# Attention by units: where the rows turned back are put, and what the value product waits for

## The diff under test

The rows of a unit are turned back into spare columns (288 to 433) of the second half of a score buffer, just ahead of the scores that go into that buffer: ahead of tile 7 those of unit 0, ahead of tiles 0, 2, 4 and 5 of the next pair those of units 1 to 4. VectorE takes the rows after it has taken that tile's maximum. `pvo` holds value products alone, and a value product waits for the copy of the one before (`s_o`), not for its rows (`s_x`). `o_sb` is used in turn. The last unit's product is made in the next pair's tile step 1 instead of 2, and copied at step 2 instead of 3. Scores wait also for the rows taken from their buffer.

```diff
-        O_COLS, X_COLS = slice(0, P), slice(2 * P, 2 * P + 2 * XW)
+        X_COLS = slice(HALF, HALF + 2 * XW)
+        BACK = {7: 0, 0: 1, 2: 2, 4: 3, 5: 4}
...
         @block.tensor
+            def rows_back(hp, u, par, out):
+                pe.wait_ge(s_o, hp * NU + u + 1)
+                pe.matmul(out, o_sb[:, (par + u) % 2, :],
+                          id_wg[:, bass.ds(hp % PPB, 1), :, :].rearrange("p k h w -> p (k h w)"),
+                          start=True, stop=True).then_inc(s_back, 1)
+            def back_beside(hp, i, par):
+                u = BACK[i]
+                if i == 7:
+                    rows_back(hp, u, par, scores[:, (par + i) % 2, 1, X_COLS])
+                elif not isinstance(hp, int) or hp > 0:
+                    rows_back(hp - 1, u, 1 - par, scores[:, (par + i) % 2, 1, X_COLS])
+            def buffer_free(hp, i):
+                ge(pe, s_negm, hp * NT + i - 1)
+                if i in (0, 2, 4, 6, 7):
+                    units = {0: 1, 2: 2, 4: 3, 6: 4, 7: 5}[i]
+                    if not isinstance(hp, int) or hp > 0:
+                        pe.wait_ge(s_x, (hp - 1) * NU + units)
             def score_tile(hp, i, par):
-                n = hp * NT + i
-                ge(pe, s_negm, n - 1)
+                buffer_free(hp, i)
...
+                if i in BACK:
+                    back_beside(hp, i, par)
...
             def value_product(hp, u, par, out):
                 if out is pvo:
-                    ge(pe, s_x, hp * NU + u)
+                    ge(pe, s_o, hp * NU + u)
...
                 for i in range(NT):
-                    if has_prev and i == 3:
-                        rows_back(hp - 1, NU - 1, o_sb[:, 0, :], pvo[:, X_COLS])
                     if i + 2 < NT:
                         score_tile(hp, i + 2, par)
...
-                    if has_prev and i == 1:
-                        rows_back(hp - 1, NU - 2, o_sb[:, 0, :], pvo[:, X_COLS])
-                    if i in (4, 6, 8):
-                        rows_back(hp, i // 2 - 2, o_sb[:, 0, :], pvo[:, X_COLS])
                     if has_prev and i == 0:
                         value_product(hp - 1, NU - 2, 1 - par, pvo)
-                    if has_prev and i == 2:
+                    if has_prev and i == 1:
                         value_product(hp - 1, NU - 1, 1 - par, pvo)
...
         @block.scalar
                     if has_prev and i == 1:
-                        take_product(hp - 1, NU - 2, 0, pvo)
-                    if has_prev and i == 3:
-                        take_product(hp - 1, NU - 1, 0, pvo)
+                        take_product(hp - 1, NU - 2, 1 - par, pvo)
+                    if has_prev and i == 2:
+                        take_product(hp - 1, NU - 1, 1 - par, pvo)
...
         @block.vector
                 for i in range(NT):
                     if i < NT - 1:
                         maxima(hp, i + 1, par)
-                    elif has_prep:
-                        maxima(hp + 1, 0, 1 - par)
-                    if has_prev and i == 3:
-                        take_rows(hp - 1, NU - 1, 1 - par, pvo[:, X_COLS])
+                        if i + 1 in BACK:
+                            rows_beside(hp, i + 1, par)
+                    else:
+                        if has_prep:
+                            maxima(hp + 1, 0, 1 - par)
+                        rows_beside(hp + 1, 0, 1 - par)
                     mask(hp, i, par)
...
-                    if has_prev and i == 1:
-                        take_rows(hp - 1, NU - 2, 1 - par, pvo[:, X_COLS])
                     if i in (2, 4, 6, 8):
                         inverse(hp, i // 2 - 1, par)
-                    if i in (4, 6, 8):
-                        take_rows(hp, i // 2 - 2, par, pvo[:, X_COLS])
                     for use in PREP:
                         if has_prep and i == SLOT[use] + 1:
                             low(hp + 1, use, 1 - par, bankx)
```

More of the change, by code:

```diff
@@ L334, in build @@
         K_TAIL, Q_TAIL = slice(0, TAIL), slice(P, P + TAIL)
-        O_COLS, X_COLS = slice(0, P), slice(2 * P, 2 * P + 2 * XW)
+        X_COLS = slice(HALF, HALF + 2 * XW)
+        assert HALF + 2 * XW <= BANK
+        BACK = {7: 0, 0: 1, 2: 2, 4: 3, 5: 4}
         A_ROWS, B_ROWS = slice(0, DH), slice(DH, P)
@@ L388, in blocks @@
             body(NB - 1, (NB - 1) % 2, False)
-        last_o, last_x = scores[:, 0, 0, :], scores[:, 0, 1, :]
+        last_o = scores[:, 0, 0, :]
         hidden_banks = [scores[:, 1, 0, :], scores[:, 1, 1, :]]
@@ L712, in score_tile @@
                         pe.wait_ge(s_dup[1], (hp // 2 + 1) * 32)
+                if i in BACK:
+                    if isinstance(hp, int) and hp == 0 and i == 7:
+                        pe.wait_ge(s_small, 80)
+                    back_beside(hp, i, par)
                 buf = (par + i) % 2
@@ L761, in value_product @@
                 mm.then_inc(s_pv, 1)
[L763 to L767, removed]
             def prepare(hp, use, par, bank):
@@ L791, in last_step @@
                 value_product(hp - 1, NU - 2, 1 - par, pvo)
-                pe.wait_ge(s_negm, HP * NT)
+                rows_back(hp - 1, NU - 3, 1 - par, scores[:, 0, 1, X_COLS])
                 value_product(hp - 1, NU - 1, 1 - par, last_o)
-                rows_back(hp - 1, NU - 2, o_sb[:, 0, :], pvo[:, X_COLS])
-                rows_back(hp - 1, NU - 1, o_sb[:, 1, 0:TAIL], last_x[0:TAIL, 0:2 * XW])
+                rows_back(hp - 1, NU - 2, 1 - par, scores[:, 1, 1, X_COLS])
+                rows_back(hp - 1, NU - 1, 1 - par, scores[:, 1, 0, X_COLS])
             def step(hp, par, has_tiles, has_prev, has_prep):
@@ L806, in step @@
                         score_tile(hp + 1, i + 2 - NT, 1 - par)
+                    elif i == NT - 2:
+                        buffer_free(hp + 1, 0)
+                        back_beside(hp + 1, 0, 1 - par)
+                    else:
+                        pe.wait_ge(s_negm, HP * NT)
+                        pe.wait_ge(s_x, HP * NU - 3)
                     if has_prev or i > 0:
                         transpose_tile(*back(hp, i, par, 1))
-                    if has_prev and i == 1:
-                        rows_back(hp - 1, NU - 2, o_sb[:, 0, :], pvo[:, X_COLS])
-                    if i in (4, 6, 8):
-                        if not has_prev and i == 4:
-                            pe.wait_ge(s_small, 80)
-                        rows_back(hp, i // 2 - 2, o_sb[:, 0, :], pvo[:, X_COLS])
                     if has_prev and i == 0:
                         value_product(hp - 1, NU - 2, 1 - par, pvo)
-                    if has_prev and i == 2:
+                    if has_prev and i == 1:
                         value_product(hp - 1, NU - 1, 1 - par, pvo)
@@ L994, in take_transposes, with take_product @@
                 act.copy(to, weights_out[:, 0:(NJ if ends else NJ - 1) * P].rearrange("p (c q) -> p c q", q=P)).then_inc(s_pt, 1)
-            def take_product(hp, u, at, out):
+            def take_product(hp, u, par, out):
                 g, wide = hp * NU + u, TAIL if u == NU - 1 else P
                 act.wait_ge(s_pv, g + 1)
-                act.copy(o_sb[:, at, 0:wide], out[:, 0:wide]).then_inc(s_o, 1)
+                ge(act, s_back, g - 1)
+                act.copy(o_sb[:, (par + u) % 2, 0:wide], out[:, 0:wide]).then_inc(s_o, 1)
             HEADS = [(A_ROWS, slice(0, BODY), slice(BODY, S)), (B_ROWS, slice(BODY_B, BODY_B + BODY), slice(TAIL_B, BODY_B))]
@@ L1033, in step @@
                     take_transposes(hp - 1, MIX, 1 - par)
-                    take_product(hp - 1, NU - 2, 0, pvo)
-                    return take_product(hp - 1, NU - 1, 1, last_o)
+                    take_product(hp - 1, NU - 2, 1 - par, pvo)
+                    return take_product(hp - 1, NU - 1, 1 - par, last_o)
                 for i in range(NT):
                     if has_prev and i == 1:
-                        take_product(hp - 1, NU - 2, 0, pvo)
-                    if has_prev and i == 3:
-                        take_product(hp - 1, NU - 1, 0, pvo)
+                        take_product(hp - 1, NU - 2, 1 - par, pvo)
+                    if has_prev and i == 2:
+                        take_product(hp - 1, NU - 1, 1 - par, pvo)
                     if i in (4, 6, 8):
-                        take_product(hp, i // 2 - 2, 0, pvo)
+                        take_product(hp, i // 2 - 2, par, pvo)
                     if i < NT - 1:
@@ L1236, in step, with rows_beside @@
                     inverse(hp - 1, NU - 1, 1 - par)
-                    take_rows(hp - 1, NU - 2, 1 - par, pvo[:, X_COLS])
+                    take_rows(hp - 1, NU - 3, 1 - par, scores[:, 0, 1, X_COLS])
+                    take_rows(hp - 1, NU - 2, 1 - par, scores[:, 1, 1, X_COLS])
                     last_logits(P, slice(0, NJ - 1), hp * NU - 1, hp * 2 - 1)
-                    take_rows(hp - 1, NU - 1, 1 - par, last_x[:, 0:2 * XW])
+                    take_rows(hp - 1, NU - 1, 1 - par, scores[:, 1, 0, X_COLS])
```

(6 more changed lines are left out.)

## What the kernel has to compute

```python
scores = scale * np.matmul(q, k.transpose(0, 1, 3, 2))
thresh = np.max(scores, axis=-1, keepdims=True) - tau
scores = np.where(scores >= thresh, scores, -1000000000.0)
scores = scores - np.max(scores, axis=-1, keepdims=True)
attn = np.exp(scores)
attn = attn / (np.sum(attn, axis=-1, keepdims=True) + 1e-09)
return np.matmul(attn, v).astype(np.float32)
...
logits = np.einsum('bsd,de->bse', x, w_gate)   # x: attention's rows
local_gate = 1.0 / (1.0 + np.exp(-np.einsum('bsd,de->bse', x, w_local).squeeze(-1)))
```

## The kernel as it stood

| | before |
|---|---|
| median of 3 runs | 1176.67 us |
| the profiled execution: its own time, its span | 1177.51 us, 1175.7 us |
| TensorE matmul / VectorE / ScalarE / GpSimd busy | 91% / 44% / 33% / 40% |
| 150 to 250 us (attention): TensorE, VectorE, ScalarE, GpSimd busy | 83.85, 73.69, 63.20, 53.94 us of 100 |
| the same: granted TensorE clock, DMA share | 0.93, 0.26 |
| 490 to 510 us (experts): TensorE busy, granted clock | 20.00 of 20 us, 1.00 |
| VectorE, a tile's maximum (L1166), mean | 749 ns |
| VectorE, a tile's mask (L1175), mean | 820 ns |
| TensorE's idle time before rows turned back (L766), all 158 | 46.8 us, most of it for ScalarE's copy L1000 |

### One profiled run, no edit

How to read it: one execution, slowest core, us unless ns; L and a number is a source line. 1 busy time by engine, 2 the same in 40 slices (tenths; PEclk the granted TensorE clock), 3 DMA queues, 4 the chain that set the end, 5 groups by cost and what they waited for, 6 DMA issues and landing times.

```text
span 1175.7 us, 21158 instructions
## 1 busy us (share of the span) xinstructions
PE 1072.3 (91%) x6850; PEld 931.6 (79%) x6851; DVE 519.5 (44%) x1314; ACT 387.6 (33%) x726; POOL 466.1 (40%) x572
## 2 busy tenths in 40 slices
PE   6788788888877949999999999999999999999996
PEld 5677677777766837888888888798989989898995
DVE  7677776777777772223232233361322313131110
ACT  6556665666666641112111122230111102021110
POOL 4455554533333419488769996020101010010000
PEclk9889998998999868999999999999999999999999
DMA  8222222232222507946554645000101000010000
GB/s 220 57 61 50 50 56 55 66 73 52 50 50 60 175 23 235 356 148 198 177 180 155 218 145 177 28 28 18 37 9 46 1 29 26 18 36 9 18 1 27
DMA packets 111522, 100.36 MB, mean 85 GB/s; under 512 B 81728, under 2 KB 81728, under 8 KB 110976
## 3 DMA queue, kind: packets, MB, share of 16 engines
q1 hardware_dynamic: 98496, 71.01, 20.4%
q0 software_dynamic: 4880, 16.00, 4.4%
q10 hardware_dynamic: 8112, 12.89, 3.5%
HBM read 73.43 MB, written 22.03 MB: 81 GB/s over the span
## 4 chain that ended last, share of the span: by engine, by line
PE 75%; issue 7%; SPq 7%; ACT 4%; DVE 3%; DMA 2%; DVEq 0%; ACTq 0%; POOL 0%
PE scores L950 6%; PE scores L949 6%; PE scores L951 6%; PE scores L863 4%; PE scores L865 4%; PE ptr L863 4%; PE scores L864 4%; PE ptr L865 4%; PE ptr L864 4%; PE pvo L756 4%; PE ptr L734 3%; PE bankx L863 3%; PE pvo L863 3%; PE bankx L865 3%; PE pvo L865 3%
## 5 line engine op out<-in xcount | busy, mean ns | idle before, releaser
L692 POOL DMA_INDIRECT out<-xm x18 | 17.7, 985 | 356.7 <-DVE xm L1471 356.7
L515 POOL TENSOR_TENSOR thr<-tau_sb,negm 128x1 f32<-128x1 f32 x144 | 81.2, 564 | 164.7 <-DVE s_neg L1166 163.3
L987 ACT ACTIVATE e_sb<-s_neg,negm 128x576 f32<-128x576 f32 x144 | 111.9, 777 | 71.2 <-DVE s_neg L1166 71.0
L1139 ACT ACTIVATE hTc<-scores 128x384 fp32r<-128x384 f32 x96 | 46.9, 492 | 253.7 <-PE scores L951 248.7
L950 PE MATMUL scores<-xnT,w_hl 128*128 128x384 f32 x384 | 129.2, 337 | 0.0
L949 PE MATMUL scores<-xnT,w_hl 128*128 128x384 f32 x384 | 129.2, 336 | 0.0
L951 PE MATMUL scores<-xnT,w_hl 128*128 128x384 f32 x384 | 129.2, 336 | 0.0
L622 POOL TENSOR_TENSOR w_hl<-w_raw,w_hl 128x4096 fp32r<-128x4096 f32 x14 | 126.7, 9053 | 1.1
L722 PE MATMUL scores<-kT,q1T 128*128 128x288 f32 x320 | 109.2, 357 | 14.0 <-DMA q1T<-q1T 10.4
L1166 DVE TENSOR_SCALAR_CACHE_REDUCE s_neg<-scores 128x576 f32<-128x576 f32 x144 | 107.9, 749 | 10.4 <-PE scores L723 9.0
L1457 DVE SCALAR_TENSOR_TENSOR hTc<-scores,hTc 128x384 fp32r<-128x384 f32 x96 | 53.0, 555 | 127.1 <-ACT hTc L1139 127.0
(11 more groups left out here) (226 smaller groups left out, 2304.9 us busy)
## 6 DMA issues: line engine op xcount, KB each, us to landing
w_raw<-in_moe_w SPq DMA_DIRECT2D x16, 2048.0 KB, 9.4
w_raw<-in_moe_w_ch SPq DMA_DIRECT2D x4, 2048.0 KB, 8.9
y_sorted<-y_sb ACTq DMA_DIRECT2D x25, 256.5 KB, 3.6
x_sorted<-ring SPq DMA_DIRECT2D x23, 256.0 KB, 5.4
xg<-x_sorted ACTq DMA_DIRECT2D x23, 256.0 KB, 5.7
q1T<-q1T SPq DMA_DIRECT2D x30, 144.0 KB, 2.4
q_raw<-in_q SPq DMA_DIRECT2D x32, 128.0 KB, 2.4
v_raw<-in_v SPq DMA_DIRECT2D x32, 128.0 KB, 2.4
```

The lines of the kernel that those rows point to most:

```text
L987: act.activation(e_sb[:, (par + i) % 2, :], s_neg[:, i % 3, :], ACT.Exp, bias=negm[:, m:m + 1], scale=-1.0).then_inc(s_exp, 1)
```

## Forecast, written ahead of the run

The prediction took attention's pair period to be bound by a chain through VectorE's last rows and SyncE's program order; +0.3 us a pair plus up to 1.5 us slow return gave +5 to +27, taken as +17: 1194 us, range 1170 to 1212.

## Timing with the edit

Run time went up by 1.7%.

The changed kernel takes 1196.82 us (median of 4 runs, 1196.28 to 1197.37) beside 1177.37 us before: a ratio of 1.0171, 95% interval [1.0149, 1.0193].

A forecast was written before the change was run, and what follows sets the result against it.

The forecast's parts named there:

- The rows-to-scores half is unchanged, 10.2 us: Attention, SyncE's program order: from a pair's last rows through stores, loads and query copy to next scores stays 10.2 us.
- The query copies end about 0.9 us earlier, since VectorE loses two waits: Attention, scores to last rows: VectorE no longer waits twice for rows, so query copies end about 0.9 us earlier.
- The last rows come about 1.2 us later, behind the low query parts and one more maximum: Attention, VectorE: last rows stand behind low query parts (1.39 us) and a maximum (0.75 us), about 1.2 us later.
- +0.3 us a pair: Attention, scores to last rows: estimated net lengthening of each head pair's period, before any slow TensorE return.
- the row product of 0.25 us: Attention, TensorE: one row product of 0.25 us enters ahead of a pair's first scores.
- TensorE waits 4 to 5 us for the query copy: Attention, before the next pair's work: TensorE, having finished early, waits 4 to 5 us for the query copy.
- The slow return costs 1.5 us a pair at most: Attention, TensorE behind the query-copy wait: slow work on the path costs about 1.5 us a pair at most.
- A pair takes 25.35 us, and TensorE does not set it: Attention before the change: 16 head pairs have a period of 25.35 us, which TensorE does not set.
- +17 us: Whole kernel: the value taken from a range of +5 to +27 us over 15 pairs.
- no slow return (+5): Attention over 15 pairs: low end of the expected loss, +5 us.
- one of 1.5 us in all 15 pairs (+27): Attention over 15 pairs: high end of the expected loss, +27 us, with about 1.5 us slow return a pair.

## Afterwards

### Why the prediction was right

The forecast was 1194 us, slower, from a chain that the change does not shorten, a longer way to the last rows, and TensorE's slow return. It measured 1196.82 us.

- **Main cause.** A pair's period is the way from its first scores to its last rows, plus the way from those rows to the next pair's first work. The second, 10.16 us after the change and 10.17 before, is SyncE's program order: three stores that wait for the rows, six loads, then the query copy. The change takes a 2.7 us wait from TensorE, but not from this loop, so TensorE arrives early and waits 4.82 to 5.22 us for the query copy in each of 13 pairs. It comes back at half clock, with the pair's first work on the loop: kept busy in that wait with 40 transposes whose results nothing uses, the changed kernel took 1168.49 us instead of 1196.82, 2.26 us a pair less and 0.75% faster than the kernel before. With SyncE's loads issued ahead of its stores, so that the last rows no longer hold the loads up, it took 1128.87 us.
- **"The rows-to-scores half is unchanged, 10.2 us."** Right: 10.16 us measured, and 10.16 us again with VectorE's low query parts moved behind the last rows.
- **"The query copies end about 0.9 us earlier, since VectorE loses two waits."** Right in kind, too small: the stretch from the key transposes to the end of these copies fell by 1.41 us.
- **"The last rows come about 1.2 us later, behind the low query parts and one more maximum."** 0.95 us in the trace. With the low parts (1.39 us) moved behind the last rows the kernel took 1173.06 us, 1.75 us a pair less, so their place is on the loop.
- **The net of these, "+0.3 us a pair".** This is 1.2 - 0.9; the row product of 0.25 us that the forecast names beside them is not in it, and with it the net would be +0.55.
- **"TensorE waits 4 to 5 us for the query copy."** 4.82 to 5.22 us.
- **"The slow return costs 1.5 us a pair at most."** This term was too small: 2.26 us by the run that keeps TensorE busy. The estimate came from one pair of the kernel before, where sixteen value matmuls behind the old 2.70 us wait took 1.65 us. Of that kernel's 14 pairs, eight show 1.98 us, three 1.65 or 1.66 and three 1.09; after the change all 13 show 1.98. Two other pairs of the kernel before, from TensorE's timeline:

```profile
280.02 0.85 PE L766 MATMUL pvo<-id_wg,o_sb 128*128 x2 [2.57 <-ACT o_sb L1000]
...
282.62 1.98 PE L756 MATMUL pvo<-pT,v_raw 128*64 128x128 f32 x16
...
284.95 0.61 PE L722 MATMUL scores<-kT,q1T 128*128 128x288 f32 x1
...
331.85 0.52 PE L766 MATMUL pvo<-id_wg,o_sb 128*128 x2 [2.57 <-ACT o_sb L1000]
...
333.26 1.09 PE L756 MATMUL pvo<-pT,v_raw 128*64 128x128 f32 x16
...
334.50 0.40 PE L722 MATMUL scores<-kT,q1T 128*128 128x288 f32 x1
```

The same work takes 4.93 us (284.95 - 280.02) in the one and 2.65 us (334.50 - 331.85) in the other: 2.28 us, close to the 2.26 us measured. The trace of the kernel before held the rows to size the term.

- **"A pair takes 25.35 us, and TensorE does not set it."** So it is in the pair read. Over 13 pairs the mean was 25.73 us: in four of them TensorE, slow behind its old wait (1.98 us each time), came later than the query copy and did not wait for it. Part of the slow return was thus paid before the change too, and the loss is 1.60 us a pair, not the 1.94 us by which the pairs compared differ.
- **The count, and luck.** 1.60 us a pair over 13 pairs is 20.8 us; the next pair gives some back, as no loads follow the stores there (23.11 us, 388.38 to 411.49), and 17.6 us are left at attention's end. The forecast reached +17 us as a middle between no slow return (+5) and one of 1.5 us in all 15 pairs (+27). The slow return came in full in each of 13 pairs, at 2.26 us; the gain at the query copies was also underrated, by 0.5 us, and the kernel before was slower than the pair read. The mechanism was right; that the number came within 3 us is partly luck, as these errors offset one another.

The Trainium skill, "TensorE: Matmul & The Clock Gate", section "HAM oscillation — how this bites in real kernels", tells of a matmul kernel whose compute per tile is shorter than its wait for a DMA, and which therefore starts every tile throttled. The trace agrees as to the start behind such a wait, though a pair's work here is far longer than the wait: each of the 13 pairs starts at 1.2 GHz, the lower of the two levels (granted clock 0.50 at 306.7 to 311 us, for one). The rows turned back ahead of the first scores take 0.85 us there, and 0.52 us where TensorE was kept busy.

Expected wrongly on the way: that the kernel before, with SyncE's loads ahead of its stores, would gain only the wait for the query copy (1165 to 1172 us). It took 1158.13 us, and its slow stretches went too (granted clock 1.00 instead of 0.93).

### What to carry to other kernels

Follow the chain of waits past the wait that a change removes: if the loop closes over a queue's program order, the time saved on an engine turns into a longer wait at the other end of that loop. A wait that moves can also cost more where it lands, because TensorE's slow return then falls on work that everything waits for. Stores that wait for results late in a step do not belong ahead of loads and copies that the next step waits for, on an engine that issues in order; here the same change made the kernel 1.7% slower with that order and 2.6% faster with the loads ahead of the stores. With the loads first SyncE's row of issues stayed on the loop, started by another event, so the chain has to be followed again after each step.

### What was not expected of the hardware

Two waits of one length can be followed by either clock. In the kernel before, TensorE waits 2.57 to 2.71 us for the last copy in each pair. At 306.47 us the matmuls behind it run at half clock (0.69 us for the pair of matmuls, sixteen value matmuls 1.65 us); at 331.85 us, one pair later, at full clock (0.52 and 1.09 us). In the same kernel with SyncE's loads ahead of its stores, waits of this length were followed by full clock throughout (granted clock 1.00). In the changed kernel with that order, waits of 2.71, 2.18 and 2.20 us were followed by half clock and three other waits of 2.2 us were not. The 5 us waits after the change ended at half clock every time. What decides for the short ones was not tried and stays open.

The clock can also fall after TensorE is back at work. In the kernel before, behind the wait of 2.71 us that ends at 49.64 us, the granted clock is 1.00 until 50.10 and 0.50 from 51.40 to 53.30 us, with TensorE busy in between.

Issuing can outlast moving: after the change, three stores and six loads take SyncE 6.6 us (351.39 to 358.02) ahead of a query copy that lands in 2.45 us.
